# Block sums of the weights on GpSimd in the two feed-forward layers, and the last chunk stored in six blocks

## The edit

The four sums of each half are formed by GpSimd for all halves whose weights are made, in the order of the halves, with the two `power` steps of the norm placed between them; VectorE's `part_sum` and all its calls are gone. The last chunk is stored by six DMAs of 128 tokens, each after one more copy to `stage`.

```diff
             def store(K):
 
                 c = K % CHUNKS
-                sp.wait_ge(s_y, 6 * (K + 1))
-                if K < CHUNKS:
+                if K < LAST:
+                    sp.wait_ge(s_y, 6 * (K + 1))
+                if K == LAST:
+                    y = stage[:, :, :].rearrange("p d t -> p (d t)")
+                    for i in range(CT // P):
+                        sp.wait_ge(s_y, 6 * K + i + 1)
+                        sp.dma_start(out[c * CT + i * P:c * CT + (i + 1) * P, :],
+                                     y[:, i * DM:(i + 1) * DM]).then_inc(s_out, 16)
+                elif K < CHUNKS:
...
-            sp.wait_ge(s_out, 16 * CHUNKS)
+            sp.wait_ge(s_out, 16 * (CHUNKS - 1) + 16 * (CT // P))
...
-            def part_sum(half, i):
...
-                dve.tensor_tensor(to, a, b, op).then_inc(s_w_sum, 1)
...
-                if first and U != SECOND - 1:
-                    part_sum(2 * U + 2, 0)
-                    part_sum(2 * U + 2, 1)
...
-                if second and U > 0:
-                    part_sum(2 * U + 3, 0)
...
             attention_steps(pool, step)
-            for K in range(1, CHUNKS):
-                power(K)
+            for half in range(2, 2 * UNITS):
+                if half == 2 * FU // 2 + 2:
+                    power(1)
+                if half == 2 * FU:
+                    power(2)
+                if made(half):
+                    part_sums(half)
```

More of the change, by code:

```diff
@@ L1403, in front @@
                     part_lo(1, i)
-                for i in range(4):
-                    part_sum(2, i)
                 out_rows_lo(0, 0)
@@ L1446, in unit @@
                 sum_three(U, 0)
-                if first and U != SECOND - 1:
-                    part_sum(2 * U + 2, 2)
                 if u == 2 and norm:
@@ L1456, in unit @@
                 quadrant(U, 0, 1)
-                if first and U != SECOND - 1:
-                    part_sum(2 * U + 2, 3)
                 if u == 2 and norm:
@@ L1500, in rest_of_unit @@
                     part_lo(2, 3)
-                if second and U > 0:
-                    part_sum(2 * U + 3, 0)
                 sum_three(U, 1)
-                if second and U > 0:
-                    part_sum(2 * U + 3, 1)
                 if U == 0:
@@ L1510, in rest_of_unit @@
                 hidden_rest(U, 1)
-                if second and U > 0:
-                    part_sum(2 * U + 3, 2)
                 if ends:
@@ L1517, in rest_of_unit @@
                 hidden_lo(U, 1)
-                if second and U > 0:
-                    part_sum(2 * U + 3, 3)
                 if ends:
@@ L1530, in rest_of_unit @@
                     part_lo(2 * U + 3, 1)
-                if U in (0, SECOND - 2):
-                    for i in range(4):
-                        part_sum(3 if U == 0 else 2 * SECOND, i)
                 if ends:
```

## The program it belongs to

```python
scores = scale * np.matmul(q, k.transpose(0, 1, 3, 2))     # q, k, v: (4, 8, 576, 64)
thresh = np.max(scores, axis=-1, keepdims=True) - tau
scores = np.where(scores >= thresh, scores, -1000000000.0)
attn = softmax(scores)
x = (attn @ v).transpose(0, 2, 1, 3).reshape(2304, 512)
x = x / np.sqrt(np.mean(x * x, axis=-1, keepdims=True) + 1e-06) * rms_g
x = (silu(x @ wg1) * (x @ wv1)) @ wo1                      # wg1, wv1: (512, 1536), wo1: (1536, 512)
out = (silu(x @ wg2) * (x @ wv2)) @ wo2                    # out: (2304, 512)
```

## Where the time went without the edit

| | before |
|---|---|
| three runs, us | 1164.54, 1164.49, 1163.93 (median 1164.49) |
| the profiled execution's own time, its span | 1165.88, 1164.0 |
| mean granted TensorE clock | 0.998 |
| PE busy | 1121.6 us, 96% |
| DVE (VectorE) busy | 782.5 us, 67% |
| ACT (ScalarE) busy | 551.5 us, 47% |
| POOL (GpSimd) busy | 246.3 us, 21%, none of it but two small operations after the attention stage |
| share of the chain that ended last | PE 84%, DVE 8%, issue 3%, ACT 2% |

### One profiled run, no edit

One profiled execution on the slowest core, in us unless ns is written; L12 is line 12 of the kernel. 1 busy time (PEld: TensorE's weight loads), 2 busy tenths in 40 slices (PEclk: granted clock), 3 DMA queues, 4 the chain that ended last, 5 costly groups with the idle time before them and its releaser, 6 DMA issues.

```text
span 1164.0 us, 18640 instructions
## 1 busy us (share of the span) xinstructions
PE 1121.6 (96%) x6572; PEld 988.4 (85%) x6572; DVE 782.5 (67%) x1660; ACT 551.5 (47%) x1024; POOL 246.3 (21%) x294
## 2 busy tenths in 40 slices
PE   5899999998999999999999999999999999999997
PEld 4777777775689899999999999889989999999996
DVE  6788888889778786555665456877866446644542
ACT  5788888786754434422243223644344222442222
POOL 4788887888400000000000000000000000000000
PEclk9999999999999999999999999999999999999999
DMA  5455447471396566735556552676566654565431
GB/s 132 130 130 123 116 116 185 99 143 42 111 351 257 191 259 252 298 146 221 200 199 243 192 208 80 238 289 245 223 247 252 223 211 154 199 227 198 162 128 54
DMA packets 80268, 217.40 MB, mean 187 GB/s; under 512 B 28480, under 2 KB 42816, under 8 KB 70976
## 3 DMA queue, kind: packets, MB, share of 16 engines
q1 hardware_dynamic: 77520, 215.80, 54.1%
q10 hardware_dynamic: 2672, 0.60, 0.3%
HBM read 149.33 MB, written 58.21 MB: 178 GB/s over the span
## 4 chain that ended last, share of the span: by engine, by line
PE 84%; DVE 8%; issue 3%; ACT 2%; POOL 1%; DMA 0%; SPq 0%; DVEq 0%; POOLq 0%
PE psum L739 14%; PE psum L741 14%; PE psum L740 14%; PE psum L635 6%; PE psum L664 6%; PE psum L688 5%; PE psum L800 4%; PE psum L801 4%; PE psum L798 4%; PE psum L784 4%; PE psum L785 4%; PE psum L786 4%; DVE probs L1222 2%; DVE h_raw L1303 1%; ACT probs_t L919 1%
## 5 line engine op out<-in xcount | busy, mean ns | idle before, releaser
L739 PE MATMUL psum<-xs,w_ring 128*128 128x384 f32 x1008 | 341.6, 339 | 6.3 <-DVE two_sum L1303 4.0
L741 PE MATMUL psum<-xs,w_ring 128*128 128x384 f32 x1008 | 338.8, 336 | 0.0
L740 PE MATMUL psum<-xs,w_ring 128*128 128x384 f32 x1008 | 338.4, 336 | 0.0
L739 PEld LDWEIGHTS psum<-xs,w_ring 128*128 128x128 f32 x1008 | 189.2, 188 | 18.5 <-DVE two_sum L1303 7.3
L740 PEld LDWEIGHTS psum<-xs,w_ring 128*128 128x128 f32 x1008 | 189.4, 188 | 5.2
L741 PEld LDWEIGHTS psum<-xs,w_ring 128*128 128x128 f32 x1008 | 189.5, 188 | 0.0
L1059 ACT ACTIVATE h_hi<-h_raw 128x384 fp32r<-128x384 f32 x144 | 75.6, 525 | 215.1 <-DVE h_raw L1334 130.3
L635 PE MATMUL psum<-k_stack,q_stack 128*128 128x288 f32 (+2 forms) x672 | 122.4, 323 | 18.3 <-DVE probs L1222 9.3
L1207 DVE TENSOR_REDUCE neg_max<-psum 128x1 f32<-128x576 f32 x144 | 108.3, 752 | 28.3 <-PE psum L635 26.8
L919 ACT ACTIVATE probs_t<-psum 128x512 f32<-128x512 f32 (+1 forms) x176 | 100.1, 569 | 52.4 <-PE psum L664 51.1
L1222 DVE SCALAR_TENSOR_TENSOR probs<-psum,thresh,probs 128x576 f32<-128x576 f32 x144 | 117.0, 813 | 11.7 <-ACT probs L909 10.6
(11 more groups left out here) (102 smaller groups left out, 1693.6 us busy)
## 6 DMA issues: line engine op xcount, KB each, us to landing
w_ring<-w_parts SPq DMA_DIRECT2D x48, 1792.0 KB, 7.4
w_parts<-w_ring SPq DMA_DIRECT2D x24, 1792.0 KB, 8.3
wo_raw<-wo SPq DMA_DIRECT2D x36, 512.0 KB, 8.7
q_stack<-q_split SPq DMA_DIRECT2D x60, 144.0 KB, 2.5
k_raw<-kT SPq DMA_DIRECT2D x28, 288.0 KB, 4.6
w_raw<-wg SPq DMA_DIRECT2D x12, 512.0 KB, 4.6
w_raw<-wv SPq DMA_DIRECT2D x12, 512.0 KB, 4.3
y<-stage SPq DMA_DIRECT2D x3, 1536.0 KB, 6.2
```

The lines of the kernel that those rows point to most:

```text
L739: pe.matmul(dst, w_hi, x_hi, start=(fresh and k == 0), stop=False, skip_group_check=True)
L740: pe.matmul(dst, w_hi, x_lo, start=False, stop=False, skip_group_check=True)
L741: mm = pe.matmul(dst, w_lo, x_hi, start=False, stop=(k == 1), skip_group_check=True)
```

## On the chip

About level: a run takes 0.36% less time than it did.

| | before | changed |
|---|---|---|
| median of 18 runs each, us | 1167.81 | 1163.11 |
| lowest to highest, us | 1163.93 to 1173.49 | 1159.16 to 1167.69 |
| ratio to before, 95% interval | | 0.9964 (0.995 to 0.9979) |
| the profiled execution's own time, its span, us | 1165.88, 1164.0 | 1164.37, 1162.5 |

The change is faster by 0.36%, which is 4.2 us of 1167.81, with an interval of 2.5 to 5.8 us.

What follows compares the result with a forecast made beforehand. It took the layers as bound by TensorE and the end by six copies, then one DMA. From 1164.5 us it took 3.2 us for the store and 2.0 us for the sums: 1159.3 us, range 1156.8 to 1162.3 us.

Steps and rivals of the forecast that it cites:

- five of six blocks fly under the copies: Kernel end: each block carries some 0.7 us of data, copies come every 0.7 us, so only the last block lands afterwards.
- estimated fixed part of 1.7 us: Final store: the 5.8 us landing less some 4.1 us of data at about 385 GB/s.
- the deduction: Final store: a little taken off for a queue of blocks, 3.4 us gained becoming 3.2 us.
- the first term of the sum: Whole kernel before the change: its time taken as 1164.5 us, from which the gains are subtracted.
- the term for the store: Kernel end: splitting the last store into six blocks gains 3.2 us.
- the term for the sums: Layers: taking 88 sums, 37 us of work, off VectorE's queue gives about 2 us back.
- this stays hidden: Layers: GpSimd's four sums take some 4 us instead of 1.7, but may start about 12 us ahead of use.
- The way to the other side: Layers: GpSimd's chain delays ScalarE, VectorE and TensorE's banks, 0.4 us in 22 halves, about 1170 us; slower chance 0.05.
- the 7.8 us of listed waits: Layers from 340 us on: TensorE's waits for VectorE, taken as the most a lighter VectorE can give.

## Afterwards

### Why the prediction was right on the direction and off by 3.8 us

**The main cause of the gain is the store in six blocks.** With that part alone, the stretch from the first of the last copies to the end was 6.5 us instead of 10.2 us, and the kernel 0.37% faster (ratio 0.9963, 0.9945 to 0.9982); with the sums alone the ratio was 1.0 (0.9979 to 1.002). The prediction had 3.2 us for it, by letting five of six blocks fly under the copies; the reasoning held, and 3.7 us came. It had let the last block take 2.4 us to land, from an estimated fixed part of 1.7 us, and took 0.2 us off for blocks that queue behind each other; a block of 256 KB landed 2.1 us after its issue while the copies made one every 0.7 us, so the landing fell by 5.8 - 2.1 = 3.7 us and the deduction was needless. The page "DMA: Bandwidth & Descriptors" of the Trainium skill, section "Anatomy of one DMA — SWDGE (gpsimd) path", puts the fixed part of one DMA at about 2.0 us, measured there on GpSimd's path, and the moving of the data at bytes / 436e9 s. An estimate by that page is 2.0 + 0.6 = 2.6 us for a block of 256 KB; the trace does not agree, with 2.1 us for these blocks, which SyncE issues.

**The step that put the time outside the range is the first term of the sum, the time of the kernel before.** The prediction took 1164.5 us for it, from three runs within 0.6 us of each other. Eighteen runs of the same kernel have a median of 1167.81 us, thirty on another occasion 1165.4 us, over 1163.0 to 1173.5 us. 3.3 us of the 3.8 us between the forecast 1159.3 and the measured 1163.1 us are this, and the other 0.5 us is the difference of the medians, 4.7 us where 5.2 us was forecast. From 1167.8 us the same terms would have given 1162.6 us. The range was drawn about a level that three runs do not fix.

**The difference was over-estimated by one microsecond: 5.2 us forecast, 4.2 us by the ratio of all runs and by the traces.** That it was no more is partly luck: the term for the store was 0.5 us too small and hid a third of the error in the term for the sums, which was 2.0 us and measured 0.45 us. The step of the mechanism that failed is "this stays hidden", said of GpSimd's four sums because they may start half a unit, about 12 us, ahead of their use. From the second unit on ScalarE never waits for them, but in the first it does. There the sums of the first half made in the layers start only when VectorE has made the low parts of the half before, at 321.56 us, and ScalarE wants them 1.6 us later. VectorE formed them in 1.6 us, GpSimd took 4.4 us; ScalarE stood for 1.71 and 0.51 us, its next copy out of PSUM came 1.3 us late, and TensorE stood 0.84 us for the bank that this copy empties. With these four sums alone put back on VectorE, 1.17 us came back. The waits that the prediction read began at 340 us, behind the unit in which this happens. The way to the other side that it named, a chain on GpSimd that makes ScalarE's high parts late, is what happened, but in one half of 22.

**The 2 us of relief are real but paid for.** The changed kernel is 2.08 us behind after the first unit and 1.58 us behind at the end of the first chunk; then it wins 1.25 us in the last chunk of the first layer and 0.74 us in the next: TensorE's waits for VectorE fell from 7.8 to 6.3 us from 340 us on, since VectorE is busy for 19 us less. With no sums formed in the layers by any engine, which leaves that part of the computation out, they take 3.47 us less than before. That is the whole worth of the relief: 0.45 us arrived, 1.17 us went into the late sums of one half, and the remaining 1.85 us into what GpSimd's work still costs elsewhere. The prediction took the 7.8 us of listed waits for the most that relief can give; the list fell by only 2.0 us for these 3.47 us. One reason is that each wait sets TensorE back by more than its listed length (below), another that the first layer's second unit, with a wait of 0.42 us that relief removes, lay ahead of the window.

**The remaining cost is that VectorE's operations take longer beside GpSimd's.** In the first unit GpSimd and VectorE work side by side on SBUF, and both get slower. Timeline rows of the changed kernel:

```profile
330.78 0.95 DVE L1347 TENSOR_TENSOR h_lo<-h_raw,h_hi 128x384 fp32r<-128x384 f32 x1
...
331.40 0.93 POOL L1592 TENSOR_TENSOR w_sum<-w_sum,w_raw 128x256 f32<-128x256 f32 x1
...
331.66 0.54 DVE L1310 TENSOR_TENSOR h_raw<-three_sum,psum 128x384 f32<-128x384 f32 x1
...
332.30 1.14 DVE L1341 TENSOR_TENSOR h_raw<-silu,h_raw 128x384 f32<-128x384 f32 x1
...
332.99 1.04 POOL L1595 TENSOR_TENSOR w_sum<-w_raw,w_sum 128x256 f32<-128x256 f32 x1
...
333.37 0.54 DVE L1310 TENSOR_TENSOR h_raw<-three_sum,psum 128x384 f32<-128x384 f32 x1
...
333.96 0.44 PE L746 MATMUL psum<-xs,w_ring 128*128 128x384 f32 x1 [0.40 <-DVE h_raw L1310]
```

Two VectorE operations that took 0.55 us before take 0.95 and 1.14 us, the sum of products behind them starts later, and TensorE waits 0.40 us for it. Two runs isolate this. With the sums of the first half back on VectorE the two operations still took 0.94 and 1.14 us, beside GpSimd's sums of the next half; with no sums formed they took 0.55 and 0.56 us. Counted from the first product, TensorE's products of these two kernels come at the same times up to here, and are 0.95 us apart behind these operations. Another 0.7 us of the 1.85 us parts them in the same way at 752 us, while the second layer's weights are made; the last 0.2 us lie at 406 to 410 us, where VectorE is slowed too (2.10 us for two operations that take 1.14 us without GpSimd's sums).

### What to carry to other kernels

A final store that waits for several copies is worth splitting by copy: the gain can be read off the end of the trace, and no later wait can take it back. Work moved from a fast engine to a slower idle one has to be checked at the first use, where nothing has been made ahead, not at the average one; and the moved work still slows the engine it was taken from where both read SBUF (by 10.0 us of busy time here). Before predicting a difference of half a per cent as an absolute time, ask how far the runs of the kernel before spread: three close ones do not tell.

### What the runs showed of the hardware

**VectorE operations with two SBUF inputs are stretched beside GpSimd's, those that read PSUM are not.** Groups of VectorE by line and shape, changed kernel, 340 to 462 us (busy us, mean ns of one):

```profile
L1347 DVE TENSOR_TENSOR h_lo<-h_raw,h_hi 128x384 fp32r<-128x384 f32 x20 | 11.8, 592 | 0.0
...
L1255 DVE SCALAR_TENSOR_TENSOR x_raw<-x_raw,g_col,stage 128x384 f32<-128x384 f32 x8 | 5.7, 733 | 0.0
L1310 DVE TENSOR_TENSOR h_raw<-three_sum,psum 128x384 f32<-128x384 f32 x10 | 5.5, 554 | 5.6 <-PE psum L748 5.6
L1310 DVE TENSOR_TENSOR two_sum<-first_sum,psum 128x384 f32<-128x384 f32 x10 | 5.5, 553 | 6.2 <-PE psum L748 6.2
...
L1242 DVE TENSOR_TENSOR stage<-stage 128x384 f32<-128x384 f32 x6 | 3.9, 654 | 0.0
```

Before, the same groups took 551, 611, 551, 551 and 550 ns. The means of 592, 733 and 654 ns come from a few operations of twice the length (up to 1092 ns), the rest being unchanged. Over all of the layers, 45 of VectorE's operations that read PSUM ran beside a sum of GpSimd's for over 0.05 us, and none took over 0.56 us; the longest of the same shape with two SBUF inputs took 1.15 us. The page "SBUF — State Buffer" of the Trainium skill, section "Who interferes with whom", says that a VectorE instruction with two SBUF inputs contends with a GpSimd instruction that reads SBUF, and one with at most one SBUF input does not; by that rule, the trace agrees. GpSimd's sums of one shape took 0.72 us at the least and 1.27 us at the most in the same kernel.

**A wait sets TensorE back by more than the profile lists.** TensorE's rows of the kernel without sums:

```profile
327.69 0.34 PE L747 MATMUL psum<-xs,w_ring 128*128 128x384 f32 x1
327.87 0.34 PE L748 MATMUL psum<-xs,w_ring 128*128 128x384 f32 x1
328.48 0.44 PE L746 MATMUL psum<-xs,w_ring 128*128 128x384 f32 x1 [0.27 <-DVE h_raw L1310]
328.76 0.34 PE L747 MATMUL psum<-xs,w_ring 128*128 128x384 f32 x1
```

Without a wait one product starts about 0.17 us after the other, though each lasts 0.34 us; the listed wait counts only from the end of the last one. Here the next product starts 0.61 us after it and the one behind that 0.28 us later, so a listed 0.27 us cost 0.55 us. The kernel before has a wait of 0.42 us at 334.58 us that this kernel has not, and fell 0.69 us behind it there. By these two rows the 7.8 us that TensorE waited before from 340 us on, in 14 waits, stood for 7.8 + 14 x 0.27 = 11.6 us, an estimate.

**The attention stage varies from one execution to the next.** TensorE's first product of the layers came between 297.66 and 302.64 us in six profiles with the same instructions up to there, the changed kernel's being the latest. TensorE's busy time in the stretch from 200 to 250 us, the changed kernel and then the one with the store alone (busy us of PE, PEld, DVE, ACT and POOL, granted clock, DMA share, GB/s):

```profile
200.00:250.00 50.00, 46.23 (x328) 33.73 (x327) 39.99 (x98) 37.02 (x67) 40.34 (x45) 0.97 0.51 109
```

```profile
200.00:250.00 50.00, 48.62 (x358) 35.58 (x356) 43.79 (x107) 39.90 (x72) 41.92 (x48) 1.00 0.54 111
```

TensorE's 1501st matmul started at 234.5 and 234.3 us in these two, its 1651st at 259.3 and 255.0 us: 4.1 us of the 4.3 us that part their first products of the layers are lost here. In the first, ScalarE waited 2.8 us once for the load of `kT`, and TensorE 2.4 us for GpSimd's normalised rows; in the other five profiles no wait of ScalarE for `kT` was over 1.7 us. A load that lands late now and then would fit, but what makes it late was not tried and stays open. The clock at the start is not it: with a granted clock of 0.76 in the first 29 us the kernel with the store alone reached the first product at 298.34 us, and with 1.00 the one with the sums alone at 298.28 us.
